# Float32 Gram matrices in a chunked delta-rule solve, in place of float16 halves

### What does this kernel compute?

```
k_n = k / (norm(k) + 1e-6)
for t in range(S):                      # B, H, S, D = 4, 8, 768, 48
    y[t]  = q[t] @ state
    state = state + beta[t] * outer(k_n[t], v[t] - state.T @ k_n[t])
x   = y as (B, S, H * D)                # 384 wide
th  = x @ w_theta
u   = x + w_tok_r @ (x * cos(th)) + w_tok_i @ (x * sin(th))
x2  = u + relu(u @ w_ch)
out = x2 + relu(layer_norm(x2) @ w_ch1) @ w_ch2
```

### What does the change do?

The masked Gram matrices are written once, in float32, to `wm`. Only the half that the inverse needs is cast to float16 (`ahi`). The residual and the outputs become one float32 product per head with float32 right sides (`u1_t`, `ub_t`), in place of two and three float16 products; the product with 4096 times the identity goes. The part r - u1 that this product gave is a subtraction on GpSimd (`rest`). Buffers move to make room.

```diff
         def inverse_buffers(i):
-            ahi[i] = sba(f"ahi{i}", [P, 2, H, P], F16)
-            alo[i] = sba(f"alo{i}", [P, 2, H, P], F16)
+            wm[i] = sba(f"wm{i}", [P, 2, H, P], F32)
...
             def residual(b, c):
                 i = c % RING
                 wait(pe, u1_ok, b, NCH, c + 1)
-                wait(pe, alo_ok, b, 4 * NCH, 4 * c + 2)
-                mm(bank_r[0][:, 0:HD], ident4096[:, :], u1_16[:, :], start=True, stop=False)
+                wait(pe, w_ok, b, 4 * NCH, 4 * c + 2)
                 for h in range(H):
-                    mm(head(bank_r[0], h), ahi[i][:, 0, h, :], head(u1_16, h), start=False, stop=False)
-                    x = mm(head(bank_r[0], h), alo[i][:, 0, h, :], head(u1_16, h), start=False, stop=(h == H - 1))
+                    x = mm(head(bank_r[0], h), wm[i][:, 0, h, :], head(u1_t, h), start=(h == 0), stop=(h == H - 1))
                 x.then_inc(res_mm, 1)
...
             def outputs(b, c):
                 i = c % RING
-                wait(pe, ahi_ok, b, 4 * NCH, 4 * c + 4)
-                wait(pe, alo_ok, b, 4 * NCH, 4 * c + 4)
+                wait(pe, w_ok, b, 4 * NCH, 4 * c + 4)
...
                 if c == NCH - 1:
-                    wait(pe, ubhi_ok, b, NCH, c + 1)
-                    wait(pe, ublo_ok, b, NCH, c + 1)
+                    wait(pe, ub_ok, b, NCH, c + 1)
                 for h in range(H):
-                    mm(head(bank_y, h), ahi[i][:, 1, h, :], head(ub_hi, h), start=(c == 0 and h == 0), stop=False)
-                    mm(head(bank_y, h), ahi[i][:, 1, h, :], head(ub_lo, h), start=False, stop=False)
-                    x = mm(head(bank_y, h), alo[i][:, 1, h, :], head(ub_hi, h), start=False, stop=(h == H - 1))
+                    x = mm(head(bank_y, h), wm[i][:, 1, h, :], head(ub_t, h), start=(c == 0 and h == 0),
+                           stop=(h == H - 1))
...
# VectorE, masked
-                wait(dve, alo_ok, b, 4 * NCH, 4 * o + u - 1)
...
-                v.tensor_tensor(wfull[u % 2][:, :, :], ps, m, ALU.mult).then_inc(w_ok, 1)
+                v.tensor_tensor(wm[o % RING][:, u // 2, 4 * (u % 2):4 * (u % 2) + 4, :], ps, m, ALU.mult).then_inc(w_ok, 1)
...
             def residual_of(b, c):
                 wait(dve, res_mm, b, NCH, c + 1)
-                wait(dve, r_ok, b, NCH, c + 1)
+                wait(dve, rest_ok, b, NCH, c + 1)
                 v.scalar_tensor_tensor(d16[:, :], bank_r[0][:, 0:HD], -pe_scale, r_t[:, :], ALU.mult, ALU.add)\
                     .then_inc(d_ok, 1)
...
# ScalarE, emit
-                if prep:
-                    a_hi(b, n, 2)
...
-                if prep:
-                    a_hi(b, n, 3)
...
# GpSimd
-            def a_lo(b, o, u):
-                wait(pool, ahi_ok, b, 4 * NCH, 4 * o + u + 1)
-                part = (slice(None), u // 2, slice(4 * (u % 2), 4 * (u % 2) + 4), slice(None))
-                g_.tensor_tensor(alo[o % RING][part], wfull[u % 2][:, :, :], ahi[o % RING][part], ALU.subtract)\
-                    .then_inc(alo_ok, 1)
+            def rest(b, c):
+                wait(pool, u1_ok, b, NCH, c + 1)
+                wait(pool, r_ok, b, NCH, c + 1)
+                g_.tensor_tensor(r_t[:, :], r_t[:, :], u1_t[:, :], ALU.subtract).then_inc(rest_ok, 1)
 
             def times_beta(b, c):
...
+                wait(pool, y_mm, b, NCH, c)
...
                 if scale:
                     scaled(b, g + 3)
                 if solve:
+                    rest(b, g)
                     times_beta(b, g)
-                if prep:
-                    a_lo(b, n, 0)
-                if solve:
                     ub_low(b, g)
-                if prep:
-                    a_lo(b, n, 1)
                 if scale:
                     natural_lo(b, g + 3)
-                if prep:
-                    a_lo(b, n, 2)
-                    a_lo(b, n, 3)
```

More of the change, by code:

```diff
@@ L103, in delta_mix_mlp @@
         end_a("z_early")
-        ahi, alo, tri, trit, stk = ([None] * RING for _ in range(5))
+        ahi, wm, tri, trit, stk = ([None] * RING for _ in range(5))
         i_last = (NCH - 1) % RING
         def inverse_buffers(i):
-            ahi[i] = sba(f"ahi{i}", [P, 2, H, P], F16)
-            alo[i] = sba(f"alo{i}", [P, 2, H, P], F16)
+            wm[i] = sba(f"wm{i}", [P, 2, H, P], F32)
             trit[i] = sba(f"trit{i}", [P, H, P], F16)
@@ L119, in delta_mix_mlp @@
         r16 = sba("r16", [P, HD], F16)
-        u1_16 = sba("u1_16", [P, HD], F16)
+        u1_t = sba("u1_t", [P, HD], F32)
         d16 = sba("d16", [P, HD], F16)
-        u_t = sba("u_t", [P, HD], F32)
-        ident4096 = sba("ident4096", [P, P], F16)
         beta = [sba(f"beta{i}", [P, H], F32) for i in range(NCH)]
@@ L131, in delta_mix_mlp @@
             tri[i] = sba(f"tri{i}", [P, H, P], F16)
+            ahi[i] = sba(f"ahi{i}", [P, H, P], F16)
             if i != i_last:
@@ L135, in delta_mix_mlp @@
         nat = [sba(f"nat{i}", [P, 3, H, P], F16) for i in range(NCH)]
-        wfull = [sba(f"wfull{i}", [P, 4, P], F32) for i in range(2)]
-        ksq = sba("ksq", [P, H, D], F32)
-        vraw = [sba("vraw0", [P, HD], F32)]
         end_a("ut")
@@ L147, in delta_mix_mlp @@
         y_t = [sba(f"y_t{i}", [P, HD], F32) for i in range(2)]
-        vraw += [sba(f"vraw{i}", [P, HD], F32) for i in range(1, RING)]
+        u_t = sba("u_t", [P, HD], F32)
         beta_mask = sba("beta_mask", [P, H, P], F32)
@@ L157, in delta_mix_mlp @@
         zt = [sba(f"zt{i}", [P, H, P], F16) for i in range(LEVELS)]
+        ksq = sba("ksq", [P, H, D], F32)
+        vraw = [sba(f"vraw{i}", [P, HD], F32) for i in range(RING)]
         vall = sba("vall", [P, STEPS, HD], F32)
@@ L279, in delta_mix_mlp @@
         ahi_ok = sem("ahi_ok")
-        alo_ok = sem("alo_ok")
+        rest_ok = sem("rest_ok")
         tt1_ok = sem("tt1_ok")
@@ L648, in level_z @@
                     wait(pe, t1_sb, b, NCH, o + 1)
-                    wait(pe, ahi_ok, b, 4 * NCH, 4 * o + 2)
+                    wait(pe, ahi_ok, b, 2 * NCH, 2 * o + 2)
                 else:
@@ L654, in level_z @@
                 for h in range(H):
-                    x = mm(dst[:, h], ahi[i][:, 0, h, :], src[:, h], start=(h == 0), stop=(h == H - 1))
+                    x = mm(dst[:, h], ahi[i][:, h, :], src[:, h], start=(h == 0), stop=(h == H - 1))
                 x.then_inc(z_mm, 1)
@@ L815, in emit @@
                     level_tt(b, l, 5)
-            pe.wait_ge(consts16, 3)
+            pe.wait_ge(consts16, 2)
             slots(pe, emit)
@@ L1051, in masked @@
                     wait(dve, bmask_ok, b, NCH, o + 1)
-                wait(dve, alo_ok, b, 4 * NCH, 4 * o + u - 1)
                 m = beta_mask[:, 4 * u:4 * u + 4, :] if u < 2 else over_heads(upper, 4)
                 ps = bank_tr[(u + 1) % 2][:, :].rearrange("p (h t) -> p h t", h=4)
-                v.tensor_tensor(wfull[u % 2][:, :, :], ps, m, ALU.mult).then_inc(w_ok, 1)
+                v.tensor_tensor(wm[o % RING][:, u // 2, 4 * (u % 2):4 * (u % 2) + 4, :], ps, m, ALU.mult).then_inc(w_ok, 1)
             def tt1(b, o):
                 i = o % RING
-                wait(dve, ahi_ok, b, 4 * NCH, 4 * o + 2)
-                v.tensor_tensor(trit[i][:, :, :], ahi[i][:, 0, :, :], over_heads(tt1_mask16[:, :], H), ALU.mult)\
+                wait(dve, ahi_ok, b, 2 * NCH, 2 * o + 2)
+                v.tensor_tensor(trit[i][:, :, :], ahi[i][:, :, :], over_heads(tt1_mask16[:, :], H), ALU.mult)\
                     .then_inc(tt1_ok, 1)
@@ L1096, in solution @@
                 wait(dve, u2_mm, b, NCH, c + 1)
-                v.tensor_tensor(u_t[:, :], bank_r[1][:, 0:HD], u1_16[:, :], ALU.add).then_inc(u_ok, 1)
+                v.tensor_tensor(u_t[:, :], bank_r[1][:, 0:HD], u1_t[:, :], ALU.add).then_inc(u_ok, 1)
             def state_sum(b, c):
@@ L1197, in _ @@
             v.tensor_copy(ident16[:, :], ident).then_inc(consts16, 1)
-            v.tensor_scalar(ident4096[:, :], ident, 4096.0, None, ALU.mult).then_inc(consts16, 1)
             v.tensor_copy(tt1_mask16[:, :], tt1_mask).then_inc(consts16, 1)
             zero_pads(nat[0])
-            dve.wait_ge(consts16, 3)
+            dve.wait_ge(consts16, 2)
             def before(g):
@@ L1453, in a_hi @@
                 wait(act, w_ok, b, 4 * NCH, 4 * o + u + 1)
-                cast(ahi[o % RING][:, u // 2, 4 * (u % 2):4 * (u % 2) + 4, :], wfull[u % 2][:, :, :], ahi_ok)
+                cast(ahi[o % RING][:, 4 * u:4 * u + 4, :], wm[o % RING][:, 0, 4 * u:4 * u + 4, :], ahi_ok)
             def t1(b, o):
@@ L1478, in u1 @@
                 wait(act, u1_mm, b, NCH, c + 1)
-                cast(u1_16[:, :], bank_r[1][:, 0:HD], u1_ok)
+                cast(u1_t[:, :], bank_r[1][:, 0:HD], u1_ok)
             def ub_high(b, c):
@@ L1862, in _ @@
             rotated(0, 0, 0)
+            rest(*last)
             times_beta(*last)
```

### Where does the old version spend its time?

One profiled execution on the slowest core, in us unless ns is written; L12 is line 12 of the kernel. 1 busy time (PEld: TensorE's weight loads), 2 busy tenths in 40 slices (PEclk: granted clock), 3 DMA queues, 4 the chain that ended last, 5 costly groups with the idle time before them and its releaser, 6 DMA issues.

```text
span 1084.2 us, 27924 instructions
## 1 busy us (share of the span) xinstructions
PE 917.6 (85%) x10912; PEld 853.3 (79%) x10912; DVE 683.9 (63%) x1056; ACT 525.2 (48%) x897; POOL 541.4 (50%) x449
## 2 busy tenths in 40 slices
PE   2568787778777878768979899898999999999998
PEld 2457666667566757658979889798999999999998
DVE  6668999799979999879581744815522423423331
ACT  3467787678767878765341323314322322222220
POOL 5557877687868787546452423425324224133110
PEclk9879999899989999999999999999999999999999
DMA  8011212111211113023101020116011011010000
GB/s 284 2 33 38 59 35 61 34 54 39 61 33 41 52 55 110 17 67 124 45 30 59 7 80 0 57 52 218 8 37 45 7 36 44 7 36 22 8 15 22
DMA packets 36908, 55.13 MB, mean 51 GB/s; under 512 B 6464, under 2 KB 33344, under 8 KB 36800
## 3 DMA queue, kind: packets, MB, share of 16 engines
q1 hardware_dynamic: 36800, 53.59, 15.2%
HBM read 39.42 MB, written 14.16 MB: 49 GB/s over the span
## 4 chain that ended last, share of the span: by engine, by line
PE 46%; DVE 17%; issue 17%; POOL 15%; ACT 3%; DMA 0%; POOLq 0%; DVEq 0%; SPq 0%; ACTq 0%
PE bank L828 13%; PE bank L829 13%; PE bank L830 13%; POOL alo L1780 4%; POOL nat L1771 3%; DVE r L1257 3%; POOL beta_mask L1755 2%; POOL ksq L1750 2%; DVE turns L1253 1%; POOL ub_t L1787 1%; POOL nat L1774 1%; DVE z L1265 1%; DVE r L1255 1%; DVE turns L1251 1%; DVE zt L1071 1%
## 5 line engine op out<-in xcount | busy, mean ns | idle before, releaser
L1780 POOL TENSOR_TENSOR alo<-wfull,ahi 128x512 f16<-128x512 f32 x96 | 112.0, 1170 | 8.3 <-ACT ahi L1435 7.6
L1071 DVE TENSOR_TENSOR zt<-bank,const 128x512 f16<-128x512 f32 x144 | 98.9, 687 | 25.8 <-PE bank L655 23.6
L1384 DVE SCALAR_TENSOR_TENSOR h_lo<-bank,h_hi 128x384 fp32r<-128x384 f32 x96 | 53.2, 557 | 95.2 <-ACT h_hi L1701 95.2
L828 PE MATMUL bank<-w_hi,h_hi 128*128 128x384 f32 x288 | 97.4, 338 | 6.4 <-ACT h_hi L1701 6.4
L1435 ACT ACTIVATE trit<-bank 128x512 f16<-128x512 f32 x144 | 85.6, 594 | 32.7 <-PE bank L684 29.3
L828 PE MATMUL bank<-xn_hi,w_hi 128*128 128x384 f32 x288 | 97.4, 338 | 3.6 <-issue 2.6
L828 PE MATMUL bank<-wtok,z 128*128 128x384 f32 x288 | 97.6, 339 | 2.8 <-DVE z L1265 2.8
L1701 ACT ACTIVATE h_hi<-bank 128x384 fp32r<-128x384 f32 x96 | 47.2, 492 | 103.6 <-PE bank L830 103.6
L829 PE MATMUL bank<-xn_lo,w_hi 128*128 128x384 f32 x288 | 97.0, 337 | 0.0
L830 PE MATMUL bank<-xn_hi,w_lo 128*128 128x384 f32 x288 | 96.9, 336 | 0.0
L829 PE MATMUL bank<-wtok,z 128*128 128x384 f32 x288 | 96.8, 336 | 0.0
(11 more groups left out here) (175 smaller groups left out, 2928.8 us busy)
## 6 DMA issues: line engine op xcount, KB each, us to landing
kq<-k_tokens SPq DMA_DIRECT2D x24, 192.0 KB, 2.4
kq<-q_tokens SPq DMA_DIRECT2D x24, 192.0 KB, 2.5
vall<-v_tokens SPq DMA_DIRECT2D x4, 1152.0 KB, 11.9
vraw<-v_tokens SPq DMA_DIRECT2D x24, 192.0 KB, 2.8
x_attention<-y_t SPq DMA_DIRECT2D x24, 192.0 KB, 1.9
xn<-x_attention SPq DMA_DIRECT2D x4, 1152.0 KB, 5.7
x_second<-ut SPq DMA_DIRECT2D x24, 192.0 KB, 1.9
x<-x_second SPq DMA_DIRECT2D x8, 576.0 KB, 3.8
```

The source lines that it names most:

```text
L828: mm(dst, ah, bh, start=(start and k == 0), stop=False)
L1071: v.tensor_tensor(first_half(zt[lv], lv), compact(bank_z, lv), mask, ALU.mult).then_inc(z_sb, 1)
L1384: v.scalar_tensor_tensor(h_lo[:, f, :], banks[2 + f % 3][:, 0:TB], 0.0, h_hi[:, f, :].bitcast(F32), ALU.max, ALU.subtract).then_inc(hlo_ok, 1)
L1780: g_.tensor_tensor(alo[o % RING][part], wfull[u % 2][:, :, :], ahi[o % RING][part], ALU.subtract)\
```

### What were the times without the change?

| what | before |
|---|---|
| time, median of three runs (lowest to highest) | 1086.84 us (1084.16 to 1087.44) |
| span of the profiled execution | 1084.2 us (its own time is not listed apart; the lowest of the three runs is 1084.16) |
| TensorE busy, whole span | 917.6 us (85%) |
| VectorE busy, whole span | 683.9 us (63%) |
| ScalarE busy, whole span | 525.2 us (48%) |
| GpSimd busy, whole span | 541.4 us (50%) |
| steady step of the first stage (240 to 310 us) | 17.50 us |

### Faster or slower?

Run time went up by 3.6%.

| what | before | after |
|---|---|---|
| median time (lowest to highest), same chip | 1087.14 us (1084.16 to 1088.48) | 1126.92 us (1123.02 to 1127.86) |
| ratio to before, 95% interval | 1 | 1.0363 [1.034, 1.0386] |
| GpSimd busy, whole span | 541.4 us | 442.9 us |
| ScalarE busy | 525.2 us | 505.0 us |
| VectorE busy | 683.9 us | 671.8 us |

The kernel became 40 us slower. Three of the four engines work less, and TensorE works 67 us more.

The account below looks back on a forecast made before the run. VectorE, in its fixed order, was taken as nearest to a limit: +1.9 stall, +0.3 outputs, less about 0.9 lighter contention is +1.3 us a step, some +31 us over 24 steps, less a little at the ends: 1112 us, between 1088 and 1136.

Parts of the forecast that it names:

- The stall before d: Attention stage: VectorE waits some 1.9 us a step before d, as r - u1 stands behind knq on GpSimd.
- The residual is hidden behind that stall: TensorE's float32 residual, starting at 263.06 us, is hidden until 266.75 us behind VectorE's wait for r - u1.
- Outputs 0.3 us: The float32 output products come late in the step on TensorE and may cost 0.3 us.
- 0.9 us of lighter contention a step: Fewer GpSimd subtractions disturb VectorE less in the attention stage, a gain of about 0.9 us a step.
- the ends: Steps at the ends of the kernel: a little to come off the some +31 us over 24 steps.
- The way to the other side: VectorE loses 2.2 us of waits a step against 1.9 added: about 1080 us; chance of over 0.3% faster 0.13.
- fy's wait: On VectorE, scaling by fy takes 1036 ns for eight numbers in a row, probably time spent behind GpSimd.

### Why was the prediction right, and which term was off?

The forecast was 1112 us, 1088 to 1136, slower with a chance of 0.81. Measured were 1126.92 us, 39.8 us above before (ratio 1.0363 [1.034, 1.0386]).

**Main cause.** Two delays of about the same price, one of them foreseen, against gains of about the price of one.

- VectorE starts d, the residual that is corrected with, 2.87 us after rnorms, the reciprocal of the norms, in place of 0.93. Two new waits end there, one just behind the other: the level product that VectorE evicts before d stands behind a float32 residual of 1.98 us on TensorE, and d itself needs r - u1, which on GpSimd stands behind knq (the scaled k and q), which needs rnorms.
- s_lo, the low half of the new state, took 1972 ns on VectorE in place of 969, because GpSimd's beta_mask of 1.89 us, with the four subtractions gone, now runs beside it. TensorE waits for s_lo, and behind that wait its granted clock fell from 1.00 to about 0.5 of full speed for some 3.5 us, in 12 of the 20 full steps.

With r - u1 moved ahead of knq the kernel took 1113.6 us, with the residual made of float16 products (of r in place of u1, which tells the time alone) 1120.3 us, and with both, which ends the first delay, 1083.3 us. With beta_mask held until s_lo is made, which ends the second, it took 1092.5 us, and with all three 1053.1 us, 0.9676 of before. The steps of the traces at a granted clock of 1.00 show the same (steps that have s_lo):

| kernel | rnorms to d | s_lo | step |
|---|---|---|---|
| before | 0.92 to 0.96 us | 0.98 to 1.08 us | 17.49 to 17.66 us |
| changed | 2.86 to 2.87 us | 2.10 to 2.28 us | 19.23 to 19.24 us |
| changed, first delay ended | 0.71 to 0.95 us | 2.10 to 2.28 us | 17.57 to 17.79 us |
| changed, second delay ended | 2.86 to 2.88 us | 0.54 us | 17.58 to 17.70 us |
| changed, both ended | 0.71 to 0.93 us | 0.54 us | 15.89 to 16.22 us |

With either delay alone the step is about as long as before; with both it is 1.7 us longer. In the three steps of the changed kernel that have no s_lo, d is as late as in the others, and yet they take 17.35 us, against 17.46 before. So the delay of d is no cause of the whole loss by itself, though 21 steps of 1.94 us would be 40.7 us. From the last rnorms to the last d, the last three chunks, another 12.9 us were lost, 5.8 of them in one wait for r - u1 behind the next stage's work on GpSimd; the steps before the first solve gained 4.5.

**The stall before d: right.** The forecast gave some 1.9 us a step, from the end of rnorms, knq and a subtraction of about 926 ns; d comes 1.94 us later, and the subtraction takes 996 ns. The 20 steps of the traces were 35.3 us shorter without this delay, 1.8 us a step.

**"The residual is hidden behind that stall": right for this kernel, incomplete as a cause.** It is hidden: with float16 products in its place the time fell by only 6.6 us. But it ends only 0.7 us before the other wait, so that it holds most of the delay by itself when GpSimd's subtraction comes early (13.4 us gained, 43.7 with both). No row before the change priced a float32 product of 48 columns. After it, the residual shows as 16 matmul instructions in 1.98 us for eight products, 0.25 us each, where the 17 float16 products before took about 0.7 us in all (263.06 to 263.80 us).

**Outputs 0.3 us: about right.** Idle time before y_t rose from 1.7 to 8.7 us, 7.0 / 24 = 0.29 us a step, of which the profile puts 4.5 us to the outputs' products and 4.2 to fy. The outputs were not tried apart, so this stays a reading of the trace.

**0.9 us of lighter contention a step: the term that was mis-sized.** The forecast expected VectorE to gain this from a lighter GpSimd. It did gain 23.1 us on the two passes over trit, the transposed triangle (1115 and 1247 ns to 679 and 721), and 3.2 us on fy, the scaling of the outputs, together 1.1 us a step. But the same removal let GpSimd's next beta_mask (1891 ns) move up beside s_lo, which went from 969 to 1972 ns and lost 20.0 us. Net it is about 0.3 us a step of VectorE's time, not 0.9. With beta_mask held until s_lo was made, s_lo took 540 ns and the kernel 1092.5 us; with one subtraction put back on GpSimd the two passes were at 1023 and 1283 ns again. The gain looked for from the removed subtractions was there, and was spent a few instructions later.

**How near 1112 us came is in part luck.** The 0.6 us a step by which this term was off makes 14 us, as much as lies between 1112 and 1127. But the steps at a lower clock, some 9 us, were in no term, and for the ends the forecast took 6 us off (from +31 to +25), where in the traces all that lies outside the 20 full steps became 9.1 us longer (12.9 + 0.7 - 4.5).

**The way to the other side** (VectorE loses all of fy's wait and 1.2 us more, 2.2 us a step against the stall's 1.9, for 1080 us) did not come about: fy still took 904 ns, now beside the low half of k (nat) and not beside alo. Its sum also left out the 0.3 us of the outputs, with which it would have given no change.

What stays open: how far both delays can be taken away with the float32 residual kept. The subtraction ahead of knq and the later beta_mask were not run together without the float16 residual; if their gains added, the kernel would come to about 1126.9 - 13.4 - 34.4 = 1079 us, an estimate from the two runs.

### What carries over to other kernels?

Where an engine takes over a new operand of a tight chain, look at what stands in front of it in that engine's fixed order, and what that waits for; here a 1 us subtraction let its reader start 1.94 us later in each step by standing behind an instruction that waits for later data. When work is taken off GpSimd, write down what moves up into the gap and which VectorE instruction it then runs beside, because the contention may move and not vanish; here 26.3 us were gained on three VectorE instructions and 20.0 lost on a fourth. When a delay times the number of steps comes to the whole loss, look for steps that have the delay and lose nothing. And if one fix gives little, look for a second wait that ends just behind the first, and take both away in one run before ruling either out.

### What did the runs show of the hardware that was not expected?

s_lo (64x384, two inputs in SBUF) took 540 ns with beta_mask held back, and 2.22 us when it was started 0.08 us after a beta_mask of 1.89 us, ending 0.41 us after it. In the kernel before it ended 0.40 us after the alo that it ran beside. In these rows the VectorE instruction ends 0.4 us after GpSimd's running instruction, which is less than the 0.54 us that it takes alone. The level evictions, which have one input in PSUM, took 687 ns in both kernels. The Trainium skill, "GPSIMD Engine Reference", section "Key points", says that GpSimd shares its SBUF interfaces with VectorE and contends with VectorE instructions that have two SBUF inputs; these traces agree and give the price, up to 1.7 us for one instruction of 0.54 us.

A float32 product of a 128x128 matrix with 48 columns shows as two matmuls and two weight loads, 0.25 us in a row of eight products (1.98 us), about ten times the 0.025 us at which the float16 products followed each other (263.24, 263.27, 263.29 us). The weight loads' mean is 204 ns in the residual, against 96 ns in float16. The Trainium skill, "TensorE: Matmul & The Clock Gate", section "Weight-path perf modes", says that the fast weight load is not used for float32; the longer loads agree with that.
